# Rounding the first weights once, reordering the first products, and moving low parts from DVE to POOL

**Profiler page.** How to read it: one execution, slowest core, us unless ns; L and a number is a source line. 1 busy time by engine, 2 the same in 40 slices (tenths; PEclk the granted TensorE clock), 3 DMA queues, 4 the chain that set the end, 5 groups by cost and what they waited for, 6 DMA issues and landing times.

```text
span 2219.2 us, 52747 instructions
## 1 busy us (share of the span) xinstructions
PE 2214.3 (100%) x19452; PEld 1826.2 (82%) x19452; DVE 1803.1 (81%) x2926; ACT 1451.3 (65%) x2562; POOL 2.3 (0%) x10
## 2 busy tenths in 40 slices
PE   9999999999999999999999999999999999999999
PEld 7888888888888888888888888888888888888887
DVE  8977888778888788887888877888778887788876
ACT  8766666666666666666666666666666666666665
POOL 0000000000000000000000000000000000000000
PEclk9999999999999999999999999999999999999999
DMA  4101101011000110001100011000110110100100
GB/s 135 48 25 33 33 14 28 24 33 33 17 26 24 33 33 17 26 24 33 33 17 26 24 33 33 17 26 26 31 33 18 29 28 24 33 26 22 28 17 25
DMA packets 37973, 65.91 MB, mean 30 GB/s; under 512 B 4544, under 2 KB 9280, under 8 KB 37952
## 3 DMA queue, kind: packets, MB, share of 16 engines
q1 hardware_dynamic: 37440, 65.09, 10.6%
q10 hardware_dynamic: 512, 0.53, 0.1%
HBM read 19.47 MB, written 12.58 MB: 14 GB/s over the span
## 4 chain that ended last, share of the span: by engine, by line
PE 99%; DVE 0%; DMA 0%; ACT 0%; issue 0%; DVEq 0%; SPq 0%
PE h_ps L282 46%; PE y_ps L282 31%; PE rest_ps L282 21%; PE h_ps L283 1%; PE y_ps L283 0%; PE rest_ps L283 0%; DVE conv L716 0%; PE h_ps L324 0%; DMA x_raw<-x_tiles 0%; PE y_ps L391 0%; PE rest_ps L391 0%; ACT inp L552 0%; DVE conv L712 0%; DVE y L872 0%; DVEq L58 0%
## 5 line engine op out<-in xcount | busy, mean ns | idle before, releaser
L282 PE MATMUL h_ps<-inp,win_hi 64*128 64x512 f32 x3064 | 1020.1, 386 | 0.0
L283 PE MATMUL h_ps<-inp,win_hi 64*128 64x512 f32 x3064 | 1020.1, 386 | 0.0
L476 ACT ACTIVATE g_hi<-g 128x512 fp32r<-128x512 f32 x1024 | 635.7, 632 | 331.0 <-DVE g L755 185.0
L282 PE MATMUL y_ps<-g_hi,wout 64*128 64x512 f32 x2040 | 787.4, 386 | 0.0
L283 PE MATMUL y_ps<-g_hi,wout 64*128 64x512 f32 x2040 | 787.4, 386 | 0.0
L468 ACT ACTIVATE act<-h_ps 128x512 f32<-128x512 f32 x1024 | 555.1, 594 | 350.4 <-PE h_ps L283 346.7
L760 DVE TENSOR_TENSOR g_lo<-g,g_hi 128x512 fp32r<-128x512 f32 x1024 | 687.0, 691 | 106.7 <-ACT g_hi L476 64.6
L282 PEld LDWEIGHTS h_ps<-inp,win_hi 64*128 64x128 f32 x3064 | 563.8, 184 | 121.1 <-ACT win_hi L450 0.4
L282 PE MATMUL h_ps<-inp,win_lo 64*128 64x512 f32 x1532 | 591.4, 386 | 0.0
L283 PE MATMUL h_ps<-inp,win_lo 64*128 64x512 f32 x1532 | 591.4, 386 | 0.0
L283 PEld LDWEIGHTS h_ps<-inp,win_hi 64*128 64x128 f32 x3064 | 563.8, 184 | 0.1
(11 more groups left out here) (82 smaller groups left out, 2264.7 us busy)
## 6 DMA issues: line engine op xcount, KB each, us to landing
inp<-inp SPq DMA_DIRECT2D x128, 256.0 KB, 3.6
x_raw<-x_tiles SPq DMA_DIRECT2D x32, 259.0 KB, 3.2
out_tiles<-y SPq DMA_DIRECT2D x31, 256.0 KB, 2.0
x_raw_rest<-x_rest SPq DMA_DIRECT2D x31, 131.0 KB, 3.1
out_tiles<-y_rest SPq DMA_DIRECT2D x31, 128.0 KB, 2.3
stage_out<-w_out_a SPq DMA_DIRECT2D x4, 384.0 KB, 5.7
stage_in<-w_in_b SPq DMA_DIRECT2D x4, 384.0 KB, 3.5
stage_out<-w_out_b SPq DMA_DIRECT2D x4, 384.0 KB, 3.7
```

What stands on the lines that cost most here:

```text
L282: nc.tensor.matmul(banks[0][:, :], left[0], right[0], start=start, stop=stop)
L283: return nc.tensor.matmul(banks[1][:, :], left[1], right[1], start=start, stop=stop or stop_high)
L476: nc.scalar.activation(g_hi[:, c % RING, :], g[:, c % RING, :], ACT.Copy).then_inc(g_hi_ready, 1)
```

**Starting point.**

| | us |
|---|---|
| median of 3 runs | 2221.09 (2220.72 to 2221.17) |
| the profiled execution's own time | 2221.01 |
| its span in the profile | 2219.2 |
| PE busy in the span | 2214.3 (19,452 matmuls) |
| DVE busy | 1803.1 |
| ACT busy | 1451.3 |
| POOL busy | 2.3 |

**Computes.**

```python
# causal depthwise convolution, 7 taps per head, taps normalised by softmax
w = np.exp(w - w.max(-1, keepdims=True)); w = w / (w.sum(-1, keepdims=True) + 1e-9)
x = conv(w, x)                    # (4*4096, 192)
# layer A                         # w_in (192, 2048), w_out (2048, 192)
h = x @ w_in;  r = np.maximum(h, 0.0);  x = (r * r) @ w_out
# layer B                         # its own weights, the same shapes
h = x @ w_in;  x = np.maximum(0.01 * h, h) @ w_out
```

**Change tried.** The first tile's main features are rounded half by ACT and half by DVE, with a semaphore of its own for the DVE half. The first four chunks' products are put in another order: both pairs' hi*hi products with the first weights come first, and pair 1's other main products come last. The low parts of the first weights, of the first piece of the input weights and of all four quarters of layer A's output weights are made by POOL in place of DVE. In the first tile's layer A, pair 6 is squared by ACT too, piece 2 of the input weights is rounded between the activations and the roundings of pair 1, and the low part of piece 4 is made at an earlier place in pair 6.

```diff
--- before.py
+++ after.py
@@ -136,6 +136,7 @@
         first_rest_done = sem("first_rest_done")
         first_loaded = sem("first_loaded")
         first_hi_ready = sem("first_hi_ready")
+        first_half_ready = sem("first_half_ready")
         first_lo_ready = sem("first_lo_ready")
         conv_step = [sem(f"conv_step{k}") for k in range(2)]
         win_hi_ready = sem("win_hi_ready")
@@ -172,7 +173,7 @@
             return 4 * tile + 1 if m == A else tile + 1
 
         IDENT_STEPS = 4
-        SQUARED = (2, 3, 4, 5)
+        SQUARED = (2, 3, 4, 5, 6)
         WHOLE = CHUNKS - RING
 
         PIECES = ([(A, 0, slice(2, 3))] + [(A, q, slice(0, UNITS)) for q in range(1, QUARTERS)] + [(A, 0, slice(0, 2))]
@@ -329,12 +330,14 @@
                     return product(A, p, 0, False, 2, w, v, start, stop)
 
                 pe.wait_ge(first_hi_ready, 1)
+                pe.wait_ge(first_half_ready, 1)
                 pe.wait_ge(in_hi_ready[A], 1)
                 main(0, first_hi, HI, start=True)
+                main(1, first_hi, HI, start=True)
+                pe.wait_ge(in_lo_ready[A], 1)
+                main(0, first_hi, LO)
                 pe.wait_ge(first_lo_ready, 1)
                 main(0, first_lo, HI)
-                pe.wait_ge(in_lo_ready[A], 1)
-                main(0, first_hi, LO)
                 pe.wait_ge(win_hi_ready, 1)
                 pe.wait_ge(in_rest_hi_ready[A], 1)
                 rest(0, HI, HI)
@@ -342,12 +345,11 @@
                 rest(0, LO, HI)
                 pe.wait_ge(in_rest_lo_ready[A], 1)
                 rest(0, HI, LO, stop=True).then_inc(h_ready, 2)
-                rest(1, HI, HI, start=True)
+                rest(1, HI, HI)
                 rest(1, LO, HI)
                 rest(1, HI, LO)
-                main(1, first_hi, HI)
-                main(1, first_lo, HI)
-                main(1, first_hi, LO, stop=True).then_inc(h_ready, 2)
+                main(1, first_hi, LO)
+                main(1, first_lo, HI, stop=True).then_inc(h_ready, 2)
 
             def first_rest():
 
@@ -549,7 +551,7 @@
 
                 t = inp[buffer(A, 0)]
                 sc.wait_ge(conv_step[0], TAPS)
-                nc.scalar.activation(t[:, HI, 0, :], conv[:, :], ACT.Copy,
+                nc.scalar.activation(t[:, HI, 0, COLS[0]], conv[:, COLS[0]], ACT.Copy,
                                      scale=tap_inv[:, 0:1]).then_inc(in_hi_ready[A], 1)
                 sc.wait_ge(first_rest_done, 1)
                 nc.scalar.activation(t[:, HI, 2, :], rest_ps[0][:, :], ACT.Copy,
@@ -594,8 +596,8 @@
                 nc.scalar.activation(tap_w[:, k, :], tap_exp[:, k, :], ACT.Copy,
                                      scale=tap_inv[:, k:k + 1]).then_inc(tap_w_ready, 1)
             split_out_hi(1)
-            phase(A, 0, {}, {0: [lambda: split_in_hi(2)],
-                             1: [lambda: split_out_hi(2), lambda: split_in_hi(3)],
+            phase(A, 0, {1: [lambda: split_in_hi(2)]},
+                            {1: [lambda: split_out_hi(2), lambda: split_in_hi(3)],
                              3: [lambda: split_out_hi(3)],
                              4: [lambda: split_conv_hi(1)],
                              5: [lambda: split_in_hi(4)],
@@ -635,6 +637,27 @@
 
         @block.gpsimd
         def _(gp):
+            def split_first_weights_lo():
+
+                gp.wait_ge(first_hi_ready, 1)
+                nc.gpsimd.tensor_tensor(first_lo, first_stage, first_hi.bitcast(F32),
+                                        ALU.subtract).then_inc(first_lo_ready, 1)
+
+            def split_first_in_lo():
+
+                gp.wait_ge(win_hi_ready, 1)
+                nc.gpsimd.tensor_tensor(piece(win_lo, 0), staged(0), piece(win_hi, 0).bitcast(F32),
+                                        ALU.subtract).then_inc(win_lo_ready, 1)
+
+            def split_out_lo(q):
+
+                chunks = slice(q * QC, (q + 1) * QC)
+                gp.wait_ge(wout_hi_ready, q + 1)
+                nc.gpsimd.tensor_tensor(wout[A][:, chunks, 2 * P:2 * D], stage_out[q % 2][:, :, 0:P],
+                                        wout[A][:, chunks, 0:P].bitcast(F32), ALU.subtract).then_inc(wout_lo_ready, 1)
+                nc.gpsimd.tensor_tensor(wout[A][:, chunks, D:2 * P], stage_out[q % 2][:, :, P:D],
+                                        wout[A][:, chunks, P:D].bitcast(F32), ALU.subtract).then_inc(wout_lo_ready, 1)
+
             nc.gpsimd.memset(zeros[:, :].bitcast(F32), 0.0).then_inc(warm_zeros, 1)
             gp.wait_ge(warm_zeros, 1)
             nc.gpsimd.memset(ident[:, :, :], 0.0).then_inc(ident_step, 1)
@@ -647,6 +670,10 @@
             gp.wait_ge(ident_step, IDENT_STEPS)
             gp.wait_ge(tap_sum_ready, 1)
             nc.gpsimd.tensor_scalar(tap_den[:, :], tap_sum[:, :], 1e-9, None, ALU.add).then_inc(tap_den_ready, 1)
+            split_first_weights_lo()
+            split_first_in_lo()
+            for q in range(QUARTERS):
+                split_out_lo(q)
 
 
         @block.vector
@@ -657,15 +684,18 @@
                 nc.vector.tensor_tensor(piece(win_lo, k), staged(k), piece(win_hi, k).bitcast(F32),
                                         ALU.subtract).then_inc(win_lo_ready, 1)
 
-            def split_first_weights_lo():
-
-                ve.wait_ge(first_hi_ready, 1)
-                nc.vector.tensor_tensor(first_lo, first_stage, first_hi.bitcast(F32),
-                                        ALU.subtract).then_inc(first_lo_ready, 1)
+            def split_first_half_hi():
+
+                t = inp[buffer(A, 0)]
+                ve.wait_ge(conv_step[0], TAPS)
+                ve.wait_ge(tap_inv_ready, 1)
+                nc.vector.tensor_scalar(t[:, HI, 0, COLS[1]], conv[:, COLS[1]], tap_inv[:, 0:1], None,
+                                        ALU.mult).then_inc(first_half_ready, 1)
 
             def split_first_main_lo():
 
                 t = inp[buffer(A, 0)]
+                ve.wait_ge(first_half_ready, 1)
                 ve.wait_ge(in_hi_ready[A], 1)
                 nc.vector.scalar_tensor_tensor(t[:, LO, 0, :], conv[:, :], tap_inv[:, 0:1],
                                                t[:, HI, 0, :].bitcast(F32), ALU.mult,
@@ -684,6 +714,7 @@
                 s, m, qm = q % 2, q // QUARTERS, q % QUARTERS
                 chunks = slice(qm * QC, (qm + 1) * QC)
                 ve.wait_ge(wout_hi_ready, q + 1)
+                ve.wait_ge(wout_lo_ready, 2 * q)
                 nc.vector.tensor_tensor(wout[m][:, chunks, 2 * P:2 * D], stage_out[s][:, :, 0:P],
                                         wout[m][:, chunks, 0:P].bitcast(F32), ALU.subtract).then_inc(wout_lo_ready, 1)
                 nc.vector.tensor_tensor(wout[m][:, chunks, D:2 * P], stage_out[s][:, :, P:D],
@@ -817,21 +848,19 @@
             nc.vector.reciprocal(tap_inv[:, :], tap_den[:, :]).then_inc(tap_inv_ready, 1)
             for k in range(4, TAPS):
                 conv_tap(0, k, 0)
-            split_first_weights_lo()
+            split_first_half_hi()
             split_first_main_lo()
-            split_in_lo(0)
             split_first_rest_lo()
+            ve.wait_ge(win_lo_ready, 1)
             split_in_lo(1)
-            split_out_lo(0)
             main, rest = ([lambda part=part, k=k: conv_tap(part, k, 1) for k in range(TAPS)] for part in range(2))
-            phase(A, 0, {2: main[2:4], 3: main[4:6], 4: [lambda: split_out_lo(3), *rest[0:1]], 5: rest[1:4]},
-                  {0: [lambda: split_out_lo(1), *main[0:1]],
+            phase(A, 0, {2: main[2:4], 3: main[4:6], 4: rest[0:1], 5: rest[1:4], 6: [lambda: split_in_lo(4)]},
+                  {0: main[0:1],
                    1: [lambda: split_in_lo(2), *main[1:2]],
-                   2: [lambda: split_out_lo(2)],
                    3: [lambda: split_in_lo(3), *main[6:7]],
                    4: [lambda: split_main_lo(A, 1)],
                    5: rest[4:7],
-                   6: [lambda: split_in_lo(4), lambda: split_rest_lo(A, 1)]}, SQUARED)
+                   6: [lambda: split_rest_lo(A, 1)]}, SQUARED)
             phase(A, CHUNKS, {},
                   {0: [lambda: leave_psum(A, 0, 0), lambda: split_in_lo(5)],
                    1: [lambda: split_out_lo(4)],
```

**Outcome.** Change in run time: +0.14%.

The change made the kernel slower: 2224.52 us, the median of 22 runs (2222.85 to 2225.05), against 2220.98 us before (22 runs, 2220.72 to 2221.61). The ratio is 1.0014 with a 95% interval of [1.0008, 1.002], so +3.5 us. The profiled execution took 2224.69 us with a span of 2222.5 us, against 2221.01 and 2219.2. So 3.3 us of the difference lie in the span, from the first instruction to the last, and 0.4 us lie outside it.

A forecast was written before the change was run, and what follows sets the result against it. TensorE was taken to bound the kernel, so only its start could move the end. Blocking cost 1.2 + 0.6 us, less 0.35 and about 0.5: 0.9 us later; weighed with free overlap, 2221.7 us, range 2220.5 to 2223.0.

The forecast's parts named there:

- Only the start can move the end: Whole kernel: TensorE is busy without a gap from 14.6 us, so work moved off DVE there shortens nothing.
- About 0.35 us from halving the rounding: Kernel start: halves on two engines save about 0.35 us, and the new order keeps TensorE fed until low parts come.
- the step that failed: Kernel start: POOL's 512 columns (1.2 us) fall between taps and rounding, its next 256 (0.6 us) before the input's low part.
- POOL's operation and DVE's taps exclude each other: Last taps, from about 7.5 us: one waits for the other, adding POOL's 1.2 us; chance 0.65, against 0.35 for free overlap.
- its own sign of this: Timeline before: POOL's two-column operation (0.61 us) ended at 5.96 us, just as the DVE tap beside it ended.
- hidden by the early products: First products: early hi products were to hide about 0.5 us of the delay from POOL's work.
- Its terms as written: Kernel start: 1.2 + 0.6 us, less 0.35 us from the halves and about 0.5 us hidden, given as 0.9 us later.
- its two cases: Whole time: blocking between POOL and DVE, chance 0.65, 2222.0 us; free overlap side by side, chance 0.35, 2220.7 us.
- the second step that failed: TensorE: taken as at full clock from 14.6 us; the sum had no term for the clock.

**Why the prediction was wrong.**

**The cause of the 3.5 us.** POOL's subtractions and DVE's operations on SBUF take turns: while one runs, the other waits. This stretches the end of the first tile's convolution and DVE's half of the rounding, so that the first product starts 1.60 us late. With the low parts back on DVE and all else of the change kept, the kernel took 2221.09 us against 2221.13 before; with the low parts moved to POOL and nothing else it took 2223.38. Behind the idle time TensorE's granted clock falls to 0.50 for 3.4 us in the profiled run, and fifteen of 22 runs have a lower mean clock; this costs another 1.4 to 1.5 us. With the idle time filled by products of zeros the kernel took 2223.47 us, and none of ten runs had the lower clock. A further 0.2 us goes in the first products (7.11 us to the first one with output weights, with the clock at 1.00, against 6.91 before): their weights wait for DVE's low part of the input, itself held up by POOL (1.11 us in place of 0.75). The last 0.4 us lie outside the profiled span, and their cause is open: the time outside the span is 2.2 us in every run of the change, and 1.8 us before, with the low parts alone moved, and with all but the low parts.

**Only the start can move the end: right for what the span shows.** From the first product with output weights (16.84 us before, 20.18 after) to the last tiles (2151.05 and 2154.39) the shift stays at 3.34 us. It does not hold in general: with the low parts moved to POOL and nothing else, 0.8 of the 2.17 us by which the last product came late were lost after 26 us, where TensorE waited for low parts that DVE made too late.

**About 0.35 us from halving the rounding: not realised.** The halves are real (0.51 us on ACT and 0.35 on DVE at the same time, against 0.73 on ACT alone), but without the POOL work the whole rest of the change was worth 0.04 us, inside the noise. In the profiled run of that kernel TensorE was not ready: the rounding was done at 9.51 us, and TensorE's own convolution of the rest and warm-up products let the first product start at 10.12. The prediction had taken the rounding as the only thing that the first product waits for. With the POOL work the halving was a loss of 0.48 us, as the step that failed shows.

**POOL's operation and DVE's taps exclude each other: right in kind, and the price of one was right.** The prediction took 1.2 us for POOL's 512 columns, and an operation with little against it took 1.26 to 1.30. The last three taps took 3.76 us in place of 2.33, 1.43 us more, because POOL's first operation stood before the second tap and its second, of 256 columns, before the third. The Trainium skill (SBUF — State Buffer, "Who interferes with whom") says that GpSimd and a DVE instruction in a mode that uses both ports, or with two SBUF inputs where GpSimd reads SBUF, take a shared pair of ports in turn, each for a whole instruction. The alternating ends of 8.46, 9.02, 9.61, 10.16, 11.27 and 11.43 us agree. The prediction called its own sign of this weak, and rightly: its rows show the two taps beside POOL's small operation as one group, from 5.12 to 6.66 us, and not the end of one.

**Which POOL operations lie on the path: the step that failed.** The sum had two operations (1.2 us before the rounding, 0.6 us before the input's low part), took off 0.35 us for the halves and let half a microsecond of the delay be hidden by the early products. A third operation was in the way: the first quarter of the output weights, 1.71 us on POOL to 11.27 us, held up the half of the rounding that the change had put on DVE, from 0.35 to 1.24 us. That half is what the first product waits for, so no early product could hide it; ACT's half had been done at 10.70 us. With the low parts on POOL but the rounding whole on ACT, the first product came 0.89 us behind the taps, as before, and 1.37 us in the change. By the chain, the taps ended 1.12 us later than before (10.16 us against 9.04: 1.43 us longer, from a first tap that began 0.31 us earlier, when its input had landed), and from their end to the first product it took 1.37 us in place of 0.89 (11.53 and 9.93 us); 1.12 + 0.48 = 1.60 us. With the input landing at the same moment it would be 1.9 us, an estimate from these numbers. The prediction had 0.9. (Its terms as written give 0.95 us, and its two cases with their chances 2221.5 us and not the 2221.7 us that it names; neither matters beside 3.5 us.)

**The granted clock: the second step that failed, a term put at nothing.** The forecast counted the idle time of TensorE as its length alone. In the profile after, TensorE was idle for 1.70 us, went on at full clock, and at about 12.8 us the granted clock fell from 1.00 to 0.50, that is from 2.4 to 1.2 GHz, until 16.2 us. The first products, up to the first with output weights, took 8.65 us; with the idle time filled and the clock at 1.00 they took 7.11. Without this fall, seven of the 22 runs show 2222.85 to 2223.29 us, all but one still above the range, which ended at 2223.0: the clock alone does not account for the miss.

**What to carry to other kernels.**

An idle POOL is no free help for DVE: look at each DVE operation that will run beside it. If that one has two SBUF inputs, or is a tensor_scalar on float32 in SBUF, its time and POOL's come one after the other, so the move costs the slower pace of POOL (1.27 us for 512 columns, 0.69 on DVE) wherever DVE is on the path. Holding POOL's start back only moved the place of the conflict here (2223.15 us). Work that is shared out onto DVE to save time, as half of the rounding was, stands in the same queue. When a change delays the first real products behind a warm-up, count what the clock does behind the gap, or lengthen the warm-up with the delay.

**What was not expected of the hardware.**

- The exclusion spares a DVE operation with one input in PSUM: with POOL's start held back, the low part of the rest, read from PSUM and SBUF, took 0.75 us with POOL's 1.30 us subtraction beside it all the time, while in the same run the square of a tile in SBUF, given as both inputs, was stretched (2.93 us for two, against 1.29).
- It works both ways: in the start of the four profiled runs with this work on POOL its 512 columns took between 1.26 and 2.09 us, the long ones beside DVE's two-input operations.
- A gap of 1.7 us before the first products is followed by the lower clock in some runs and not in others: fifteen of the 22 runs of the changed kernel have a mean clock of 0.999, seven of 1.000, and with the low parts alone moved three of ten have 0.999, while the profiled one, with 1.68 us of idle TensorE, stayed at 1.00. In the three experiments whose profiles show no such gap all 30 runs have 1.000.
- The eight products of the rest's convolution, in which nothing was changed, took 3.70 us in the profiled run before and 3.95, 4.14, 4.51, 4.75 and 4.81 us in the others. It is the clock: the trace's record of it begins with the rise to the upper level, at 4.97 us before and at 5.56, 5.94, 6.68, 7.17 and 7.30 us in the others, in the same order. Ahead of the rise the profile's 1.00, also that of the whole span before, only means that nothing is on record; products of zeros follow each other 0.43 us apart, as they do at 0.50 in the change (15.12 and 15.55 us), and 0.23 us apart at 1.00. So the moment of the rise shifts TensorE's readiness by up to 1.1 us, as much as the start of this kernel has to give; what sets that moment was not tried.
